# Fourth attention block normalised earlier, and the mixture's block products in two chains of another order

**Profile.** One profiled execution on the slowest core, in us unless ns is written; L12 is line 12 of the kernel. 1 busy time (PEld: TensorE's weight loads), 2 busy tenths in 40 slices (PEclk: granted clock), 3 DMA queues, 4 the chain that ended last, 5 costly groups with the idle time before them and its releaser, 6 DMA issues.

```text
span 2001.6 us, 26486 instructions
## 1 busy us (share of the span) xinstructions
PE 1977.7 (99%) x11101; PEld 1803.0 (90%) x11101; DVE 1007.8 (50%) x1741; ACT 514.6 (26%) x912; POOL 0.8 (0%) x7
## 2 busy tenths in 40 slices
PE   6999999999999999999999999999999999999999
PEld 6999999998889888988889888898888988889888
DVE  6555554456655644654365345445543554365333
ACT  4333342343311211221132112211211221132111
POOL 0000000000000000000000000000000000000000
PEclk9999999999999999999999999999999999999999
DMA  5121120144513442143331334213442143331340
GB/s 180 64 64 48 38 85 1 64 153 179 206 44 113 153 142 82 61 142 132 111 112 64 131 121 153 88 56 120 153 142 81 61 143 132 111 112 63 142 142 32
DMA packets 60150, 211.18 MB, mean 106 GB/s; under 512 B 6144, under 2 KB 6144, under 8 KB 60032
## 3 DMA queue, kind: packets, MB, share of 16 engines
q1 hardware_dynamic: 60032, 209.49, 30.2%
HBM read 188.24 MB, written 21.23 MB: 105 GB/s over the span
## 4 chain that ended last, share of the span: by engine, by line
PE 96%; DVE 2%; ACT 1%; DMA 1%; issue 0%; SPq 0%; ACTq 0%; DVEq 0%
PE ps L768 40%; PE ps L727 35%; PE ps L621 9%; PE ps L639 9%; PE ps L581 1%; PE ps L560 1%; PE ps L659 0%; DMA attention<-in_k 0%; PE ps L567 0%; DVE relu L1341 0%; DVE stage L1261 0%; DMA x<-in_w_out 0%; ACT stage L977 0%; DVE folded L1252 0%; SPq L276 0%
## 5 line engine op out<-in xcount | busy, mean ns | idle before, releaser
L768 PE MATMUL ps<-w_dn_hi,hid_lo 128*128 128x512 f32 x1008 | 400.2, 397 | 0.0
L768 PE MATMUL ps<-w_dn_lo,hid_hi 128*128 128x512 f32 x1008 | 398.4, 395 | 0.0
L727 PE MATMUL ps<-xe,w_pair_hi 128*128 128x384 f32 x1536 | 392.3, 336 | 0.0
L768 PE MATMUL ps<-w_dn_hi,hid_hi 128*128 128x512 f32 x1008 | 391.9, 389 | 0.0
L727 PEld LDWEIGHTS ps<-xe,w_pair_hi 128*128 128x128 f32 x1536 | 282.1, 188 | 33.4
L727 PE MATMUL ps<-xf,w_pair_hi 128*128 128x384 f32 x1152 | 293.9, 336 | 3.8 <-issue 2.2
L727 PE MATMUL ps<-xe,w_pair_lo 128*128 128x384 f32 x768 | 256.6, 334 | 0.0
L727 PEld LDWEIGHTS ps<-xf,w_pair_hi 128*128 128x128 f32 x1152 | 210.7, 188 | 22.2 <-issue 2.7
L768 PEld LDWEIGHTS ps<-w_dn_hi,hid_lo 128*128 128x128 f32 x1008 | 188.8, 187 | 40.3
L768 PEld LDWEIGHTS ps<-w_dn_hi,hid_hi 128*128 128x128 f32 x1008 | 189.3, 188 | 20.6
L768 PEld LDWEIGHTS ps<-w_dn_lo,hid_hi 128*128 128x128 f32 x1008 | 188.9, 187 | 20.5
(11 more groups left out here) (133 smaller groups left out, 2311.6 us busy)
## 6 DMA issues: line engine op xcount, KB each, us to landing
xe<-folded_out SPq DMA_DIRECT2D x96, 768.0 KB, 4.4
xf<-folded_out SPq DMA_DIRECT2D x72, 768.0 KB, 4.4
raw_up<-in_w SPq DMA_DIRECT2D x32, 512.0 KB, 4.6
raw_dn<-in_w SPq DMA_DIRECT2D x32, 512.0 KB, 3.9
folded_out<-stage SPq DMA_DIRECT2D x21, 768.0 KB, 4.0
out<-x_or_acc SPq DMA_DIRECT2D x18, 256.0 KB, 2.0
attention<-in_q SPq DMA_DIRECT2D x17, 256.0 KB, 2.7
attention<-in_k SPq DMA_DIRECT2D x17, 256.0 KB, 3.6
```

The source lines that it names most:

```text
L727: last = nc.tensor.matmul(bank, w_pair[p][w][:, WEIGHT_OF[idx], c * P:(c + 1) * P], x_of(idx)[:, x, c * TILE:(c + 1) * TILE], start=(begin ...
L768: last = nc.tensor.matmul(ps[:, 2 + kk, :], h[x][:, cols_of], w_dn[w][:, 2 * pp + s_, :], start=(pp == 0 and s_ == 0 and m == 0), stop=(pp ...
```

**Starting point.**

- time, median of 3 runs: 2006.38 us (2004.37 to 2006.98)
- profiled execution: time / span: 2003.79 us / 2001.6 us
- TensorE (PE) busy: 1977.7 us, 99%
- VectorE (DVE) busy: 1007.8 us, 50%
- ScalarE (ACT) busy: 514.6 us, 26%
- mean granted TensorE clock: 0.998

**Task.**

```python
scores = scale * np.matmul(q_c, k_c.transpose(0, 1, 2, 4, 3))
attn = np.exp(scores - np.max(scores, axis=-1, keepdims=True))
attn = attn / (np.sum(attn, axis=-1, keepdims=True) + 1e-09)
x = np.matmul(attn, v_c)                     # -> (2304, 512)
...
r = np.maximum(x @ w_in, 0.0)                # 512 -> 2048
x = (s * (r * r) + b) @ w_out                # 2048 -> 512
...
P = np.exp(x @ w_gate - max)                 # (2304, 8), 8 rounds of row and column normalisation
for e in range(E):                           # 8 experts
    h = np.maximum(x @ w1[e], 0.0)           # 512 -> 1024
    out += P[:, e:e + 1] * (h @ w2[e])       # 1024 -> 512
```

**Modification.** The exponential and the normalisation of the fourth attention block move from the dense tile to the stretch ahead of it; the gate weights' split moves from there to the end of the first dense tile. In the mixture the seven products take another order and other PSUM chains: each sum now stands ahead of its product, three results are copied out of PSUM by ScalarE (p1, p7, u2), VectorE makes three additions a pair (c21, c22, c11) and c12 is read straight from bank a.

```diff
-WEIGHT_OF = (B11, T2, B21, T3, T1, T4, B22)
-PRODUCT_OF_STEP = (0, 2, None, 5, 4, 1, 6, 3)
+WEIGHT_OF = (B11, T3, T2, T4, T1, B21, B22)
+PRODUCT_OF_STEP = (0, 5, None, 3, 4, 2, 6, 1)
...
-                    if 0 <= quarter - PITCH * i - late[i] <= 10 and not (at_start and i == 0 and quarter < 4)]
+                    if 0 <= quarter - PITCH * i - late[i] <= 10 and not (at_start and i == 0 and quarter < 5)]
...
# sums
-                    pe.wait_ge(block_ready, 4 * g + 3)
+                    pe.wait_ge(block_ready, 4 * g + 2)
...
# TensorE, period
+                between(e, t, p, 0)
                 if t == 0:
                     pe.wait_ge(pair_ready, 2 * pair_no(e, p) + 2)
...
-                    pe.wait_ge(c21_made, g)
+                    pe.wait_ge(c11_made, g)
                 small_read(e, t, p)
                 product(e, t, p, 0, a, True, False)
                 if at_start:
                     logits(TILES - 2)
-                between(e, t, p, 0)
+                between(e, t, p, 1)
                 if not at_start:
-                    pe.wait_ge(c12_made, g)
+                    pe.wait_ge(block_ready, 4 * g)
                 product(e, t, p, 1, bb, True, False)
-                between(e, t, p, 1)
+                between(e, t, p, 2)
                 pe.wait_ge(p1_made, g + 1)
-                product(e, t, p, 2, a, False, True)
+                product(e, t, p, 2, a, False, False)
...
-                pe.wait_ge(u2_made, g + 1)
-                product(e, t, p, 3, bb, False, False)
                 between(e, t, p, 3)
+                pe.wait_ge(p7_made, g + 1)
+                product(e, t, p, 3, bb, False, True)
...
-                pe.wait_ge(block_ready, 4 * g + 1)
-                product(e, t, p, 4, a, True, False)
                 between(e, t, p, 4)
-                pe.wait_ge(u3_made, g + 1)
-                product(e, t, p, 5, bb, False, True)
+                pe.wait_ge(u2_made, g + 1)
+                product(e, t, p, 4, a, False, False)
                 between(e, t, p, 5)
-                small_before_p3(e, t, p)
+                pe.wait_ge(c21_made, g + 1)
+                product(e, t, p, 5, bb, True, True)
                 pe.wait_ge(c22_made, g + 1)
                 product(e, t, p, 6, a, False, True)
+                small_at_end(e, t, p)
...
# ScalarE, ahead of the dense tiles
             split_block(0)
+            exponentials(TC, TC % 2)
             take_outputs(1, 1, attn_banks(0, 1)[0], 0, 1)
...
-            exponentials(TC, TC % 2)
             split_dn(0, 0)
             act.wait_ge(small_loaded, 48)
-            nc.scalar.activation(wg_parts[:, :, 0:E], wg[:, :, :], ACT.Copy).then_inc(wg_hi_made, 1)
...
# VectorE, end of a period
+                nc.vector.tensor_tensor(p1_or_c11[:, :], bb, p1_or_c11[:, :], ALU.add).then_inc(c11_made, 1)
                 if dn_due:
                     pair_dn_lo(*dn_due)
+                take(5)
                 dve.wait_ge(block_hi_made, 4 * g + 3)
-                rest(c21(0), c21(1), p1_or_c21[:, :]).then_inc(block_ready, 1)
+                rest(c11(0), c11(1), p1_or_c11[:, :]).then_inc(block_ready, 1)
...
+                dve.wait_ge(block_hi_made, 4 * g + 4)
+                rest(c12(0), c12(1), a).then_inc(block_ready, 1)
...
                 if first_expert(e) and 4 <= g < 4 + SINKHORN:
                     read_columns(g - 4)
...
# VectorE, ahead of the dense tiles
             split_block(2)
+            normalise(TC, TC % 2)
             split_up(0, 2)
             split_dn(0, 0)
```

More of the change, by code:

```diff
@@ L98, in gated_mixture, with c11 @@
                    for x, at in (("hi", pair_hi_at), ("lo", pair_lo_at))] for p in range(PAIRS)]
-        p1_or_c21 = placed("p1_or_c21", at_attention + 14 * KB, [P, TILE])
-        u2_or_c12 = placed("u2_or_c12", at_attention + 14 * KB + 1536, [P, TILE])
-        u3_or_c22 = placed("u3_or_c22", at_attention + 14 * KB + 3072, [P, TILE])
+        p1_or_c11 = placed("p1_or_c11", at_attention + 14 * KB, [P, TILE])
+        u2_or_c21 = placed("u2_or_c21", at_attention + 14 * KB + 1536, [P, TILE])
+        p7_or_c22 = placed("p7_or_c22", at_attention + 14 * KB + 3072, [P, TILE])
         lt = placed("lt", at_attention + 14 * KB + 4608, [2 * E, TILE])
-        c11_even = [placed(f"c11_even_{x}", at_relu + 1536 * n, [P, TILE], F32R) for n, x in enumerate(("hi", "lo"))]
         folded_out = nc.dram_tensor("folded_out", (ETILES, PRODUCTS, P, 2 * SPREAD), F32).ap()
         def x_of(idx):
-            return xf[:, idx] if idx < 3 else xe[:, (0, 2, 1, 3)[idx - 3]]
-        def c11(par, x):
-            return hid[x][:, 3, :] if par else c11_even[x][:, :]
+            return xf[:, {0: 0, 1: 1, 4: 2}[idx]] if idx in (0, 1, 4) else xe[:, {2: 0, 3: 2, 5: 1, 6: 3}[idx]]
+        def c11(x):
+            return hid[x][:, 3, :]
         def c22(x):
@@ L241, in gated_mixture @@
         u2_made = sem("u2_made")
-        u3_made = sem("u3_made")
+        p7_made = sem("p7_made")
+        c11_made = sem("c11_made")
         c22_made = sem("c22_made")
         c21_made = sem("c21_made")
-        c12_made = sem("c12_made")
         block_hi_made = sem("block_hi_made")
@@ L405, in _ @@
             sp.wait_ge(up_done, FC * (2 * TILES - 1))
+            load_x_first(0, 2)
             load_x_first(0, 3)
-            load_x_first(0, 4)
             for step in (4, 5, 6, 7):
@@ L410, in _ @@
             sp.wait_ge(fold_ready, 2 * STEPS)
-            load_x_first(0, 2)
+            load_x_first(0, 4)
             load_pair_dn(0, 1)
@@ L494, in fold_steps_mixture @@
                 return {}
-            return ({"c21": 2, "c12": 3}, {"p1": 4, "c11": 5, "c22": 6, "c12": 7}, {}, {})[p]
+            return ({"c22": 2, "c12": 3}, {"p1": 4, "u2": 5, "c22": 6, "c12": 7}, {}, {})[p]
         def logits_tile(u, t, j):
@@ L763, in sums @@
                     if kk < TC:
-                        h = [c11(pp % 2, x) if s_ else c12(x) for x in range(2)]
+                        h = [c11(x) if s_ else c12(x) for x in range(2)]
                     else:
@@ L778, in between, with small_at_end @@
                     down(DENSE - 1, TILES - 1, FC - 2 + n // 2, n % 2)
-            def small_before_p3(e, t, p):
+            def small_at_end(e, t, p):
                 if not first_expert(e):
@@ L785, in small_before_p3 @@
                 if g >= 2:
-                    pe.wait_ge(c21_made, g + 1)
+                    pe.wait_ge(c11_made, g + 1)
                 if g == 2:
@@ L825, in period @@
                     logits(TILES - 2)
-                between(e, t, p, 0)
+                between(e, t, p, 1)
                 if not at_start:
-                    pe.wait_ge(c12_made, g)
+                    pe.wait_ge(block_ready, 4 * g)
                 product(e, t, p, 1, bb, True, False)
-                between(e, t, p, 1)
+                between(e, t, p, 2)
                 pe.wait_ge(p1_made, g + 1)
-                product(e, t, p, 2, a, False, True)
+                product(e, t, p, 2, a, False, False)
                 if at_start:
                     turn_logits(TILES - 2)
-                between(e, t, p, 2)
                 if after_start:
                     logits(TILES - 1)
-                pe.wait_ge(u2_made, g + 1)
-                product(e, t, p, 3, bb, False, False)
                 between(e, t, p, 3)
+                pe.wait_ge(p7_made, g + 1)
+                product(e, t, p, 3, bb, False, True)
                 if after_start:
                     turn_logits(TILES - 1)
-                pe.wait_ge(block_ready, 4 * g + 1)
-                product(e, t, p, 4, a, True, False)
                 between(e, t, p, 4)
-                pe.wait_ge(u3_made, g + 1)
-                product(e, t, p, 5, bb, False, True)
+                pe.wait_ge(u2_made, g + 1)
+                product(e, t, p, 4, a, False, False)
                 between(e, t, p, 5)
-                small_before_p3(e, t, p)
+                pe.wait_ge(c21_made, g + 1)
+                product(e, t, p, 5, bb, True, True)
                 pe.wait_ge(c22_made, g + 1)
                 product(e, t, p, 6, a, False, True)
+                small_at_end(e, t, p)
             for m in range(TC):
@@ L1010, in tile @@
                                     split_dn(0, j + 1)
+                                if j == FC - 1:
+                                    nc.scalar.activation(wg_parts[:, :, 0:E], wg[:, :, :], ACT.Copy).then_inc(
+                                        wg_hi_made, 1)
                             elif u == 0 and isinstance(t, int) and t == TILES - 1:
@@ L1040, in period @@
                 at_start = first_expert(e) and t == 0 and p == 0
-                a = bank_a(p)
+                a, bb = bank_a(p), bank_b(p)
                 up_due, dn_due = pair_up_due(e, t, p), pair_dn_due(e, t, p)
@@ L1046, in period @@
                     act.wait_ge(block_ready, 4 * g - 1)
-                nc.scalar.activation(p1_or_c21[:, :], a, ACT.Copy).then_inc(p1_made, 1)
```

(69 more changed lines are left out.)

**Outcome.** About level: a run takes 0.23% more time than it did.

The change made the kernel slower by a quarter of a per cent: 2008.43 us against 2003.3 us (medians of 22 runs each, taken in turn), ratio 1.0023 with a 95% interval of 1.0017 to 1.0029. The forecast was no change: -0.2 us by its sum, stated as -1.

A forecast was written before the change was run, and what follows sets the result against it. TensorE was taken to bound the kernel wherever the change acts. The terms -1.5 (start gap), -0.5 and +1.8 (mixture) summed to about -0.2 us, stated as -1 for possibly hidden input wait: 2005.2 us, range 2001.5 to 2008.5.

The forecast's parts named there:

- -0.2 us by its sum, stated as -1: Whole kernel: -1.5 - 0.5 + 1.8, about -0.2 us; stated as -1 because dense matmuls may hide some input wait.
- TensorE is full in the middle, so fewer additions buy nothing there.: Long middle of the mixture: TensorE always busy, so one of four additions a pair less on VectorE gains nothing.
- The gap ahead of the transpose only loses the 1.85 us of normalisation; I count 1.5 gained.: Start, 4.47 us gap before the fourth block's transpose: loses only 1.85 us of normalisation; 1.5 us gained.
- The down weights are finished 0.6 us late in three periods, 1.8 in all.: Three periods after the mixture's first: down weights finished one product before their sums; about 0.6 us each, 1.8 lost.
- The gap behind the first period shrinks by about 0.5, and dense matmuls ahead of the first product hide a little of its wait.: Mixture's first period: gap of about 1.5 us behind it shrinks by about 0.5; some input wait may be hidden.
- the sum -0.5 + 1.8 for the mixture: Mixture's first periods: 0.5 us gained in the gap behind the first, 1.8 lost on down weights in three.
- the sentence on the strongest way to slower: Mixture's first twelve periods: column sums hold TensorE 0.5 us, down weights 1.2 us each; near 2012 us; slower 0.09.

The follow-up runs named there:

- the mixture half: Kernel before with only the mixture's new product order, PSUM chains and copies; start as before: ratio 1.0020 (1.0011 to 1.0029).
- the start half alone: Kernel before with the fourth block's exponential and normalisation ahead of the first dense tile, gate weights' split at its end; mixture as before: ratio 1.0001 (0.9989 to 1.0012).

**Why the prediction was wrong.**

The main cause of the measured outcome is the mixture half: alone it took 1.0020 times the time of the kernel before (1.0011 to 1.0029), 4.0 us of the 4.6 that the ratio 1.0023 stands for; the start half alone took 1.0001 (0.9989 to 1.0012). In the mixture's first twelve periods TensorE comes to wait for what ScalarE and VectorE still do at a period's end, since only one product is left to cover it; in the trace they cost 4.3 us.

- **"TensorE is full in the middle, so fewer additions buy nothing there."** Right. VectorE's busy time fell by 109 us, and from 775 to 1950 us TensorE was busy for 1175.00 of 1175 us before and after.
- **"The gap ahead of the transpose only loses the 1.85 us of normalisation; I count 1.5 gained."** Right as a mechanism: with the normalisation out of its way VectorE takes up the second hidden chunk at 29.45 us instead of 31.23, and the block's values begin 1.78 us earlier. But the step took the clock as given, and its -1.5 us did not come: the start half alone shows no change. Behind the moved gap the granted clock stayed at half for 13.7 us in the profile after, against 3.4 before, and the same matmuls took 5.0 us more. The length varies between runs, and on average it takes back the gain: the start half alone ran from 1999.5 to 2008.7 us. With 18 matmuls in the gap, whose result nothing reads, the clock stayed up and the first pair's weights were ready 2.08 us earlier than before the change. The profile before already showed a half-clock stretch behind its gap; the prediction did not count it.
- **"The down weights are finished 0.6 us late in three periods, 1.8 in all."** Right in kind, a little small: three waits of 2.0 us in total, 2.3 with the sums that then start up more slowly (1.65 us instead of 1.39).
- **"The gap behind the first period shrinks by about 0.5, and dense matmuls ahead of the first product hide a little of its wait."** Half right. The gap shrank by 0.9 (1.6 to 0.4 + 0.3). But the dense matmul now put first has a wait of its own, for the hidden block's low part (2.4 us where the first product had waited 2.2), and the sum that needs VectorE's gate reduction now stands ahead of the sixth product instead of behind it and waits 0.8 us. Up to the last product of the second period the mixture lost 0.4 us where 0.5 was to be gained.
- **The step that failed** is the sum -0.5 + 1.8 for the mixture, +1.3 us, where the trace shows 4.3 and the timed half 4.0. Of the 3.0 us between 1.3 and 4.3, 0.9 lie in the first two periods and 0.5 in the down weights, as just said; with the 1.5 us that the start did not gain they turn the sum's -0.2 into +4.3, beside 4.6 measured. The largest part, 1.6, is a term that the sum left out: the periods with a column read, which stood in the sentence on the strongest way to slower only. The read now follows VectorE's last block of the period while the next first product waits for it. In most of these periods that costs about 0.1 us, but in the two that also split down weights for the next expert 0.5 and 0.7. Before, a sum and two products (1.39 + 2.08 us) stood between the sixth product and the next period's first sum; now one product (1.04 us) does, and what is left behind the last additions finds TensorE waiting.
- **The figure and its range.** 2005.2 us is 1.2 below the 2006.38 that three runs gave, more than the 1 us stated and the 0.2 of the sum. Over 22 runs the kernel before took 2003.3. That the measured 2008.43 lies inside the stated 2001.5 to 2008.5 is therefore luck: as a change the forecast was -1 us, and the measured one is +4.6 and clear of zero.

That the late work at the period's end is what TensorE waited for was tried directly. With VectorE's part of the split merely put ahead of the last addition the waits moved to that addition (2.0 us again, ratio 1.0017). With ScalarE's and VectorE's parts both made one step earlier, beside the matmuls that kept the clock, those waits vanished and the kernel took 0.9995 (0.9986 to 1.0004) of the time before, against 1.0008 without that move. So the late split explains the waits that went, 1.7 us net, or 2.2 by the distance from behind the first sums to the last ones. The rest of the 4.3 (the gate, the first dense matmul's wait, slower starts behind each wait) was read from the trace and not taken away one by one.

**What to carry to other kernels.**

When TensorE is full, an order of its work that saves another engine's operations buys nothing, but it moves every deadline: list what each engine does behind the last product of a period, and what the first instruction of the next one waits for, also in the rare periods that carry extra work. If two engines hand a piece of work to each other, move both halves of it, or the wait only changes its name. Where a gap of TensorE is moved rather than closed, read the granted clock behind it before counting the gain.

**What the runs showed of the hardware.**

Gaps of similar length were followed by half-clock stretches of very different length: 3.4 us behind the gap of 4.47 us before the change and 13.7 us behind the one of 3.49 us after it. Of eleven runs of the start half alone some had a mean clock of 0.999 and some 0.995, 8 us apart in time. TensorE was busy for all of the 12 us from 36 to 48 us, and the clock came back only at about 45.2, so it stayed down in spite of work. Behind a gap of 1.15 us, with matmuls ahead of it, it did not fall at all. Nor does a gap's length settle it: behind the wait of 2.4 us at the mixture's start the clock was at 0.50 in the changed kernel (485.7 to 488.0 us) and at 1.00 in the kernel with the 18 matmuls (480.4 to 482.0 us). The long stretch went with the moved gap: a mean clock of 0.996 or less stands in 2 of 33 runs before, 10 of 22 after, 5 of 11 with the start half alone and none of 11 with the mixture half alone. Of the seven profiles the three with such a mean show 13.7 us at half clock behind the gap, the other four 3.4 us or none. What decides between short and long was not tried and stays open.

The Trainium skill, page "TensorE: Matmul & The Clock Gate", section "HAM oscillation — how this bites in real kernels", counts the cost of time at the half clock as half of that time. The trace comes somewhat lower: from the values on, the changed kernel had some 12.9 us at half clock (32.33 to about 45.2 us), and the same matmuls took 15.92 us against 10.27 with the clock kept, 5.65 us more or 44%.
